# Moving one mean of squares and splitting one projection at the seam between two MLP layers

## The diff under test

Block 4's `mean_square` leaves layer 1's last group (its high and low part and its root with it) and goes into half unit 1, behind product p15; block 5's goes from behind p14 to behind p7 there. `sum_low` of both blocks is now a GpSimd instruction, no longer VectorE's, and the two roots stand together between one pair of table loads on ScalarE. Layer 1's last projection, nine matmuls in a row behind p3 of half unit 0, becomes three pieces of three matmuls behind p3, p1 and p5. Beside these, orders change: the gate functions of half unit 0 move from p6 to p12 and p7 of half unit 1, `high_out(1)` moves from p12 to p1, in the sixth to eighth half unit of a stage some token splits move to a later product, GpSimd's `product_low` of index 1 moves in the last half unit and in half unit 1, and the last four low parts of the kernel are VectorE's instead of GpSimd's.

```
-MEANS = {(1, "w2"): 0, (1, "out"): 1, (3, "w2"): 2, (4, "w2"): 3, (5, "w2"): 4}
+MEANS = {(1, "w2"): 0, (1, "out"): 1, (3, "w2"): 2, (4, "w2"): 3}
...
-HI_AT = {6: {"p15": (0,), "p3": (1,), "p10": (2, 3)},
+HI_AT = {6: {"p15": (0,), "p3": (1,), "p13": (2, 3)},
...
-         7: {"p3": (4,), "p12": (5,), "p7": (6,), "p14": (7,), "p11": (8,), "p9": (9,)},
-         0: {"p15": (10,), "p8": (11,), "p12": (12,), "p7": (13,), "p14": (14,)}}
+         7: {"p3": (4,), "p12": (5,), "p7": (6,), "p14": (7,), "p9": (8,)},
+         0: {"p15": (9,), "p3": (10,), "p8": (11,), "p12": (12,), "p7": (13,), "p14": (14,)}}
... GpSimd
+            def sum_low(b):
+                pool.wait_ge(ss_hi, b + 1)
+                nc.gpsimd.tensor_tensor(ssl, rms[:, b % 4, :], ssh.bitcast(F32), ALU.subtract).then_inc(ss_lo, 1)
...
             for name in OPENING[LATE:]:
                 low_tokens(0, name)
+            sum_low(NG2 - 2)
...
+                    if n == 1:
+                        sum_low(NG2 - 1)
                     if n < F2 // 2:
                         low_out(n)
                     product(n, 0)
-                    if n == 1:
-                        product_low(u, 0)
...
                     product(n, 1)
-                    if n > 1:
-                        product_low(u, 0)
+                    product_low(u, 0)
...
                     product(n, 2)
-                    if i < 7:
+                    late = n == 1 or i == 7 and not last
+                    if not late:
                         product_low(u, 1)
                     product(n, 3)
                     product(n, 4)
                     product(n, 5)
-                    if i == 7:
+                    if late:
                         product_low(u, 1)
...
-            for j in range(2, 6):
-                product_low(UNITS // 2 - 1, j)
... TensorE
-            def project(g, f):
+            def project(g, f, chunks=range(KC)):
...
-                    if n == 0 and name == "p3":
-                        project(NG - 1, F1 - 1)
-                    if n == 1 and name == "p14":
-                        mean_square(NG2 - 1)
+                    if n == 0 and name in ("p3", "p1", "p5"):
+                        project(NG - 1, F1 - 1, (("p3", "p1", "p5").index(name),))
+                    if n == 1 and name in ("p15", "p7"):
+                        mean_square(NG2 - 2 if name == "p15" else NG2 - 1)
... ScalarE
-                    if f in (2, 3, 4):
+                    if f in (2, 3):
                         sum_high(f)
...
-                        root(4)
                         load_silu()
...
-                        if name == "p6":
-                            for j in (3, 4, 5):
+                        if name == ("p12" if n == 1 else "p6"):
+                            for j in (3, 4, 5) if n > 1 else (3, 4):
                                 silu(n - 1, j)
...
-                    if n == 1:
-                        if name == "p1":
-                            load_sqrt()
-                        if name == "p5":
-                            sum_high(NG2 - 1)
-                        if name == "p14":
-                            root(NG2 - 1)
-                            product_high(0, 0)
-                            load_silu()
+                    if n == 0 and name == "p1":
+                        sum_high(NG2 - 2)
+                    if n == 1 and name == "p1":
+                        sum_high(NG2 - 1)
+                        high_out(1)
+                    if n == 1 and name == "p7":
+                        load_sqrt()
+                        root(NG2 - 2)
+                        root(NG2 - 1)
+                        product_high(0, 0)
+                        load_silu()
+                        silu(0, 5)
... VectorE
-                    if n == 1 and name == "p7":
-                        sum_low(NG2 - 1)
...
+            for j in range(2, 6):
+                k = 6 * (UNITS // 2 - 1) + j
+                dve.wait_ge(prod_hi, k + 1)
+                dve.wait_ge(prod_lo, k)
+                nc.vector.tensor_tensor(slots_l[k % 3], tile(UNITS - 1, RESULTS[j][0]), slots_h[k % 3].bitcast(F32),
+                                        ALU.subtract).then_inc(prod_lo, 1)
```

More of the change, by code:

```diff
@@ L756, in _ @@
                     product(n, 5)
-                    if i == 7:
+                    if late:
                         product_low(u, 1)
-                        if not last:
-                            token_sum(s + 1, "p14")
-            for j in range(2, 6):
-                product_low(UNITS // 2 - 1, j)
+                    if i == 7 and not last:
+                        token_sum(s + 1, "p14")
         @block.tensor
@@ L862, in project @@
                     wait(pe, x2_copied, KC * g)
-                for d in range(KC):
+                for d in chunks:
                     last = three(y_b[d], wA_at(Wh, f, 3, d), wA_at(Wl, f, 3, d),
                                  hh[:, f % 2, 0:t], hl[:, f % 2, 0:t], f == 0, f == F1 - 1, t)
-                last.then_inc(acc_done, 1)
+                if KC - 1 in chunks:
+                    last.then_inc(acc_done, 1)
             def mean_square(b):
@@ L1306, in snapshot @@
                     if n == 0:
-                        act.wait_ge(acc_done, F1 * NG)
+                        act.wait_ge(max1, F1 * NG)
                     nc.scalar.copy(tile(n, "e"), bank).then_inc(taken[name], 1)
@@ L1311, in snapshot @@
                     is_free(act, n, 3)
+                    if n == 0:
+                        act.wait_ge(acc_done, F1 * NG)
                     nc.scalar.copy(tile(n, "g"), bank).then_inc(taken[name], 1)
@@ L1348, in _ @@
                             product_high(u, 1)
-                    if n < F2 // 2 and name == ("p14", "p12" if n == 1 else "p5")[n % 2]:
+                    if n < F2 // 2 and name == ("p14", "p5")[n % 2] and n != 1:
                         high_out(n)
```

## The program it belongs to

```
x = attention(r, k, v, w, u)                          # 3072 x 384
h = maximum(maximum(x @ w1, x @ w2), x @ w3)          # layer 1, 384 -> 768
x = h @ w_out                                         # 768 -> 384
rms = sqrt(mean(x * x, axis=-1) + 1e-06)              # layer 2
xn = x / rms * rms_g
g, val = xn @ w_gate, xn @ w_val                      # 384 -> 1536 each
out = (g * sigmoid(g) * val) @ w_out2                 # 1536 -> 384
```

## The kernel as it stood

| engine | busy us | share of the span | instructions |
|---|---|---|---|
| TensorE matmul (PE) | 798.4 | 98% | 5076 |
| VectorE (DVE) | 491.3 | 60% | 815 |
| GpSimd (POOL) | 470.5 | 57% | 410 |
| ScalarE (ACT) | 375.3 | 46% | 813 |

### Its profile

One profiled execution on the slowest core, in us unless ns is written; L12 is line 12 of the kernel. 1 busy time (PEld: TensorE's weight loads), 2 busy tenths in 40 slices (PEclk: granted clock), 3 DMA queues, 4 the chain that ended last, 5 costly groups with the idle time before them and its releaser, 6 DMA issues.

```text
span 818.8 us, 13782 instructions
## 1 busy us (share of the span) xinstructions
PE 798.4 (98%) x5076; PEld 648.6 (79%) x5076; DVE 491.3 (60%) x815; ACT 375.3 (46%) x813; POOL 470.5 (57%) x410
## 2 busy tenths in 40 slices
PE   8899999999999999999988999999999999999997
PEld 6798987787777877788766887778888777888886
DVE  6776654555555544458875765784775586554551
ACT  4755443453443543364664443544433455434242
POOL 4634485585576665345656649766164793643635
PEclk9999999999999999999999999999999999999999
DMA  8823526526535533214032542224442342254302
GB/s 269 263 85 111 150 91 198 167 86 209 178 88 198 165 118 126 102 41 177 1 134 97 181 166 97 97 96 154 157 154 96 119 170 97 97 174 167 122 1 77
DMA packets 55427, 108.05 MB, mean 132 GB/s; under 512 B 4896, under 2 KB 40800, under 8 KB 55360
## 3 DMA queue, kind: packets, MB, share of 16 engines
q1 hardware_dynamic: 48352, 86.68, 31.4%
q10 hardware_dynamic: 7008, 20.50, 6.8%
HBM read 85.53 MB, written 20.45 MB: 129 GB/s over the span
## 4 chain that ended last, share of the span: by engine, by line
PE 83%; POOL 5%; DVE 5%; issue 4%; ACT 2%; DMA 1%; SPq 1%; DVEq 0%; POOLq 0%; ACTq 0%
PE h_b L943 8%; PE h_b L945 8%; PE h_b L944 8%; PE h_b L814 6%; PE h2y_b L814 6%; PE h_b L815 6%; PE h_b L816 5%; PE h2y_b L815 5%; PE h2y_b L816 5%; PE y_b L815 3%; PE y_b L814 3%; PE y_b L816 3%; PE at_b L777 3%; PE at_b L800 3%; POOL x L695 2%
## 5 line engine op out<-in xcount | busy, mean ns | idle before, releaser
L703 POOL TENSOR_TENSOR hl<-x,hh 128x512 fp32r<-128x512 f32 x48 | 64.0, 1334 | 53.4 <-ACT hh L1268 53.4
L814 PE MATMUL h_b<-xh,Wh 128*128 128x512 f32 (+1 forms) x246 | 92.2, 375 | 0.1
L815 PE MATMUL h_b<-xl,Wh 128*128 128x512 f32 (+1 forms) x246 | 89.2, 362 | 0.0
L816 PE MATMUL h_b<-xh,Wl 128*128 128x512 f32 (+1 forms) x246 | 88.7, 361 | 0.0
L943 PE MATMUL h_b<-XRh,Wh 128*128 128x512 f32 x200 | 79.2, 396 | 6.3 <-DVE hB L1625 3.1
L945 PE MATMUL h_b<-XRh,Wl 128*128 128x512 f32 x200 | 78.2, 391 | 0.0
L944 PE MATMUL h_b<-XRl,Wh 128*128 128x512 f32 x200 | 78.0, 390 | 0.0
L1398 DVE COPY_PREDICATED A<-mask,at_b 128x512 f32<-128x512 uint32 x46 | 34.2, 742 | 67.6 <-issue 46.6
L1023 ACT ACTIVATE A<-ident,cur 128x128 f32<-128x128 f32 x192 | 61.4, 393 | 16.9 <-DVE cur L1382 16.3
L551 POOL TENSOR_TENSOR rd<-rbuf,PR 112x256 f32<-112x256 f32 x47 | 40.2, 856 | 41.8 <-PE at_b L808 30.6
L598 POOL TENSOR_TENSOR x<-x,whi 128x768 fp32r<-128x768 f32 (+2 forms) x24 | 42.2, 1788 | 20.9 <-ACT whi L1076 20.9
(11 more groups left out here) (300 smaller groups left out, 2223.2 us busy)
## 6 DMA issues: line engine op xcount, KB each, us to landing
Wh<-mix_hi_dram SPq DMA_DIRECT2D x24, 960.0 KB, 4.7
Wl<-mix_lo_dram SPq DMA_DIRECT2D x24, 960.0 KB, 6.7
mix_hi_dram<-whi ACTq DMA_DIRECT2D x8, 960.0 KB, 4.5
kbuf<-in_kT SPq DMA_DIRECT2D x24, 256.0 KB, 3.7
rbuf<-in_rT SPq DMA_DIRECT2D x24, 256.0 KB, 4.3
knbuf<-in_k SPq DMA_DIRECT2D x24, 192.0 KB, 2.6
vbuf<-in_v SPq DMA_DIRECT2D x24, 192.0 KB, 4.9
x<-in_wA SPq DMA_DIRECT2D x6, 768.0 KB, 8.8
```

What stands on the lines that cost most here:

```text
L703: nc.gpsimd.tensor_tensor(slots_l[k % 3], tile(2 * u + 1, RESULTS[j][0]), slots_h[k % 3].bitcast(F32), ALU.subtract).then_inc(prod_lo, 1)
L814: nc.tensor.matmul(bank[:, 0:n], hi, xhi, start=first, stop=False)
L815: nc.tensor.matmul(bank[:, 0:n], hi, xlo, start=False, stop=False)
L816: return nc.tensor.matmul(bank[:, 0:n], lo, xhi, start=False, stop=last)
```

## On the chip

New time over old: 0.9849, so faster.

The kernel after takes 811.81 us (four executions, 811.08 to 812.35), the kernel before beside it 824.18 us (823.26 to 825.27): a ratio of 0.9849, with a 95% interval of 0.9832 to 0.9866. That is 12.4 us less. The profiled execution after took 812.35 us, with a span of 810.6 us.

The account below looks back on a forecast made before the run. TensorE was taken to bound the kernel, with only its few pauses to win. Terms summed to about 10 us, less a little for new short waits on ScalarE, giving likeliest 814.4 us, range 811.0 to 819.0.

Parts of the forecast that it names:

- The seam, about 6.5 us: Between layers 1 and 2, mainly half unit 2: earlier bank release and no slow matmuls together give about 6.5 us.
- 5 us for the bank: Half unit 2: the bank TensorE waits 3.08 us for is released about 5 us earlier.
- 1.7 for the slow matmuls: Half unit 2, behind the long pause: matmuls of 0.63 us apiece, some 1.7 us in all, should go.
- Layer 1's pause of 1.52 us counts for little: Layer 1's last group: TensorE's wait for block 4's low part goes, little gain, since half unit 0 then waits for ScalarE.
- About 1 us from the three pieces of layer 1's last projection: Half unit 0: the pieces spread the first banks' reads, saving about 1 us of small pauses.
- 2.7 us in the two stage changes: In each stage change, pauses of 0.63 us behind ScalarE and 0.70 behind VectorE go: 2.7 us for both.
- 1.13 us at the end: Kernel's end: TensorE's 1.13 us wait for GpSimd goes, since VectorE takes over.
- The sum, about 10 us: Whole kernel: gains total about 10 us, less a little for new short waits on ScalarE's longer run in half unit 1.
- The feared slowdown, 828 us: Half unit 2: late bank reads, two TensorE pauses over 3 us, slow matmuls after each, about 828 us; slower 0.03.

Follow-up runs that it names:

- second trace of before: The kernel before run again with no edit, against the kernel before: 822.32 us, ratio 0.9996 (0.9983 to 1.0008), trace span 820.2 us.

## Afterwards

### Why the prediction was right

The main cause of the measured gain is that one pause of TensorE at the seam of the two layers, 3.1 us long with about 1.6 us of slow matmuls behind it, has shrunk to 0.8 us with none. That is 3.9 of the 9.6 us between the traces of before and after; the rest of the seam gives 1.7, the two stage changes 2.7 and the end 1.4. The pause stands in front of product p5 of half unit 2 (a half unit is one of layer 2's 24 rounds of fifteen products), whose PSUM bank is free only after a read by VectorE that waits for GpSimd's fifth gate product of the half unit before. The largest part of the pause hung on one order on GpSimd: whether the low part of result 1 is made before or behind products 3 to 5 (of six, numbered from 0). With that order alone changed, the kernel before got 3.4 us faster by the medians (818.27 to 821.68 us; by the ratio, 0.9968, 2.6 us with an interval of 1.6 to 3.7), the pause fell from 3.08 to 1.48 us and the slow matmuls were gone; with that order alone put back, the kernel after had a pause of 3.10 us and the slow matmuls again, and its ratio to before was 0.9937 instead of 0.9849. Of the 5.6 us by which the seam is shorter (106.89 to 101.30 us from layer 1's last attention matmuls to a fixed projection in half unit 3), this order is 3.2 to 3.9 us.

The prediction was 814.4 us, with a range of 811.0 to 819.0; measured were 811.81 us. Point by point:

- *The seam, about 6.5 us.* Measured 5.59 us. The terms that were named, 5 us for the bank and 1.7 for the slow matmuls, make 6.7, and 7.7 with the 1 us for the pieces of the projection beside them; how they became 6.5 was not said. The bank was to be released about 5 us earlier; counted from the last attention matmuls it was 4.0 us (97.02 to 93.00 us to the start of p5 in half unit 2). The slow matmuls were put at 1.7 us and cost 1.6 (from p5 to the end of the stretch it was 9.87 us and is 8.30). The mechanism was as forecast, but three reasons for the earlier release were put side by side (VectorE relieved of block 5's low part, one low part of GpSimd moved, earlier pauses gone), and only the traces showed their weights. GpSimd's first five products take 2.36 us less from start to end (9.94 to 7.58): 1.6 of it is the low part of result 1, which the change moves behind them, and 0.7 a second order that the prediction did not name, the low part of result 0, which in the kernel before waited 0.73 us for ScalarE in front of the second product and now stands behind it. The products begin 1.65 us earlier (86.20 to 84.55 us); 0.3 of this goes when block 4's mean is put back, and the rest, VectorE's relief among it, was not tested alone.
- *Layer 1's pause of 1.52 us counts for little.* In the trace it counts for 0.3 us: with block 4's mean put back alone, the pause was back and the seam was 101.59 us instead of 101.30. The times, 813.35 us beside 811.81 in another comparison, leave room for 1.5. The reason for a discount was right. TensorE comes to layer 2 2.3 us earlier and loses 1.8 of it in half unit 0, where p2 waits 1.37 us for ScalarE's first copy, which starts right behind the table load (404.93 to 406.21 us, the copy at 406.34). The trace names VectorE as the releaser of that wait; the instruction that it names does not make p2's tokens, whereas p2 writes the bank which that copy has to empty, and in three traces p2 starts 0.14 us behind the copy's end.
- *About 1 us from the three pieces of layer 1's last projection.* This step failed. With the projection in one piece the seam was 101.21 us instead of 101.30, and the kernel took 812.1 us. The pieces only move a pause of half unit 0 from product p7 (1.09 us) to p2 (1.37 us).
- *2.7 us in the two stage changes.* The two pauses went, and the traces give 1.3 and 1.4 us, 2.7 us in all (against the second trace of before); a pause of 0.44 us stands in each after the change, for VectorE's read of p12, among the token splits that were moved there. The agreement is in part luck: in the second trace of before the pause behind VectorE in the first stage change was 0.45 us and not 0.70.
- *1.13 us at the end.* Measured 1.42 us: from one projection in the last half unit to the same last one of the tail it was 15.70 us (799.19 to 814.89, second trace of before) and is 14.28 us (791.04 to 805.32); the idle time goes and the restart with it.
- *The sum, about 10 us.* Beside a second trace of before the span is 9.6 us shorter, close to the sum, with 0.9 us less than forecast at the seam and 0.3 more at the end. The timed difference is 12.4 us. In later runs before took 822.3 and 821.7 us instead of 824.2, and the kernel with the projection in one piece, whose seam equals that of the kernel after, was 10.2 us faster than before (812.10 to 822.29). So the 2 to 3 us above the sum may belong to the comparison as much as to the kernel; which it is stays open.
- *The feared slowdown, 828 us.* The prediction's way to slower was ScalarE's longer run in half unit 1 (table loads, roots, a copy, a gate function) holding up the bank reads of half unit 2. That run does delay something: the high part of result 1, for which GpSimd waits 1.09 us when the low part stands in front. The change puts that low part behind the products, and the longest pause left to TensorE in half unit 2 is 0.80 us.

Where TensorE paused 3.07 to 3.10 us, matmuls of 0.63 us followed, 0.43 us from start to start instead of 0.23, the lower of the two levels of the clock (1.2 instead of 2.4 GHz), and the granted clock of the 16 us around was 0.89. Behind pauses of 0.80, 1.48 and 1.73 us there were none. The Trainium skill, "TensorE: Matmul & The Clock Gate", section "HAM oscillation — how this bites in real kernels", says that a wait of TensorE which is long enough puts its clock back to half speed for the work behind it; these traces agree, with about 1.6 us for each such pause.

### What to carry to other kernels

When a nearly full engine pauses, follow the wait to the instruction that frees the bank and then look at the order on that engine's queue: whatever stands ahead of it and is not needed soon is the first thing to move, and here moving one low part was worth 3.2 to 3.9 us in the traces, moving block 4's mean 0.3 us and splitting the projection nothing. A pause that is long enough to lower TensorE's clock costs its length and half as much again here, so shorten the longest one first. Before a gain is booked for an earlier start, check which engine sets the pace right behind it: at this seam ScalarE and VectorE took back most of what TensorE had won.

### What the runs showed of the hardware

- One addition of VectorE with both inputs in SBUF took 3.15 us (506.92 to 510.07, in the trace of the kernel that has only the orders of the stage changes and of the end changed) instead of 0.69 us while GpSimd ran three instructions of 1.28 to 1.29 us without a gap, and ended only behind GpSimd's first gap of 0.17 us, 0.54 us after the third of them (509.53). VectorE's low part of block 5 in the kernel before, 1.46 us long under an instruction of GpSimd, also ended 0.54 us after it (425.66 to 425.12) and looks like the same effect in small. The Trainium skill, "SBUF — State Buffer", section "SBUF: two separate sides", states that VectorE with two SBUF inputs and a GpSimd instruction that reads SBUF share a port pair which one of them locks for a whole instruction, so that the other one stands still; both rows agree, and the first suggests that VectorE can lose the pair several times in a row. Which instructions collide is not fixed: the same addition took 0.69 us in the trace of the kernel after, which has the same orders there.
- The clock of the opening differs between executions of one program: from 8 to 20 us the granted clock was 1.00 in one trace of the kernel before and 0.72 in another, which by 43 us was 1.28 us behind, and 1.83 us when the seam began. One trace of each kernel was not enough to compare spans: a stretch between two fixed instructions, as the seam here, leaves such differences out.
